# Reordering the prologue of a 1-core kernel: matmuls of zeros at the start, another order of first loads, weight splits and refills at other places

### Which function is being tuned?

```python
def _attn_ref(q, k, v):                      # q, k, v: 4 x 8 heads x 576 x 64
    q_d, k_d, v_d = means over 4 neighbours   # 144 rows each
    out_d = sm_attn(q_d, k_d, v_d)
    out_up = np.repeat(out_d, factor, axis=2)
    mask = np.abs(pos[:, None] - pos[None, :]) < factor
    scores = np.where(mask, scale * np.matmul(q, k.transpose(0, 1, 3, 2)), -1000000000.0)
    ...                                       # softmax, times v
    return out_up + out_local

def _moe_ref(x, w1, w2, w3, w_out):           # d_model 512, d_ff 1024
    a = x @ w1
    b = x @ w2
    h = a * b @ w3
    return h @ w_out

def _moe2_ref(x, w1, w2, w3, w_out):          # d_model 512, d_ff 768
    h = np.maximum(np.maximum(x @ w1, x @ w2), x @ w3)
    return h @ w_out
```

### What was edited?

Before its first job TensorE issues 12 matmuls over a piece of `gate` that VectorE has set to zero, into bank 7. The mask is loaded ahead of piece 2, pieces 3 to 5 ahead of `v_down`, pieces 6 and 7 ahead of `v_win`; `q` and `k` of unit 0 stay at the front. Step 0 of the product is issued by terms over four banks, each term with its own wait. The splits of the pieces of the first eight steps have positions four lower (9 ahead of their step and not 5); the reloads of their slots come at 15 behind the split and not 1.5. The low part of the first `w3` piece is taken by VectorE and not by GpSimd, with a semaphore of its own.

```diff
--- before.py
+++ after.py
@@ -46,6 +46,12 @@
 W3O = 2 * F1 * DM
 PIECES = 5 * F1
 SLOTS = 12
+WARM = 12
+
+EARLY = 1
+
+
+AHEAD, REFILL = 9, 15
 ATT = 6104
 
 
@@ -136,7 +142,7 @@
 
     out = []
     for k in range(F1):
-        out += [(4 * k - 5, ("SPLIT", 2 * k)), (4 * k - 4.9, ("SPLIT", 2 * k + 1))]
+        out += [(4 * k - AHEAD, ("SPLIT", 2 * k)), (4 * k - AHEAD + 0.1, ("SPLIT", 2 * k + 1))]
         out += [(25 + 1.55 * k, ("SPLIT", 2 * F1 + k))]
     for n in range(2 * F1):
         out.append((max(37.4 + 1.5 * n, 4 * n + 4.6), ("SPLIT", 3 * F1 + n)))
@@ -145,7 +151,7 @@
 
 def loads():
 
-    out = [(at + 1.5, ("PIECE", step[1] + SLOTS)) for at, step in weight_splits() if step[1] + SLOTS < PIECES]
+    out = [(at + (REFILL if step[1] < 2 * F1 else 1.5), ("PIECE", step[1] + SLOTS)) for at, step in weight_splits() if step[1] + SLOTS < PIECES]
     for u in range(1, UNITS):
         out += [(position("load_qk", u - 1), ("QK", u)), (position("load_v4", u - 1), ("V4", u)),
                 (position("load_v", u - 1), ("V", u))]
@@ -384,7 +390,7 @@
 
 
         stage_a = [xy[:, T * (i // 3) + S + 512 * (i % 3):T * (i // 3) + S + 512 * (i % 3 + 1)] for i in range(SLOTS)]
-        const_in = sem("const_in")
+        const_in, zeros_made = sem("const_in"), sem("zeros_made")
         qk_in = sem("qk_in")
         v_in, v4_in = sem("v_in"), sem("v4_in")
         wa_in = [sem(f"wa_in{i}") for i in range(SLOTS)]
@@ -394,7 +400,7 @@
         out_stored = [sem(f"out_stored{i}") for i in range(JP)]
 
         w_out_hi, w_out_lo = sem("w_out_hi"), sem("w_out_lo")
-        w3_hi, w3_lo = sem("w3_hi"), sem("w3_lo")
+        w3_hi, w3_lo, w3_lo_early = sem("w3_hi"), sem("w3_lo"), sem("w3_lo_early")
         w12_hi, w12_lo = sem("w12_hi"), sem("w12_lo")
         w3o_step, w3o_hi, w3o_lo = sem("w3o_step"), sem("w3o_hi"), sem("w3o_lo")
 
@@ -425,6 +431,13 @@
             if value > 0:
                 eng.wait_ge(semaphore, value)
 
+        def wait_w3(eng, m):
+
+            if m < EARLY:
+                eng.wait_ge(w3_lo_early, m + 1)
+            else:
+                eng.wait_ge(w3_lo, m - EARLY + 1)
+
         def w3_tile(m):
             return w12_half[:, :, m, :]
 
@@ -494,7 +507,7 @@
                     if kind == "w_out":
                         sp.wait_ge(w_out_lo, n + 1)
                     elif kind == "w3":
-                        sp.wait_ge(w3_lo, n + 1)
+                        wait_w3(sp, n)
                     else:
                         sp.wait_ge(w12_lo, n + 1)
                 sp.dma_start(stage_a[m % SLOTS], wa[m]).then_inc(wa_in[m % SLOTS], 16)
@@ -502,16 +515,14 @@
             load_qk(0)
             load_piece(0)
             load_piece(1)
-            load_piece(2)
             sp.dma_start(mask, mask_in).then_inc(const_in, 16)
-            load_piece(3)
+            for m in range(2, 6):
+                load_piece(m)
             load_v4(0)
-            load_piece(4)
-            load_piece(5)
             sp.dma_start(ident, ident_in).then_inc(const_in, 16)
-            load_v(0)
             load_piece(6)
             load_piece(7)
+            load_v(0)
             for m in range(8, SLOTS):
                 load_piece(m)
             run = {"PIECE": load_piece, "QK": load_qk, "V4": load_v4, "V": load_v}
@@ -634,10 +645,30 @@
                                        start=kt == 0, stop=kt == 1)
                 mm.then_inc(down_filled, 1)
 
+            def first_product(i):
+
+                if i:
+                    return
+                high, both = (lambda i: w3_tile(0)[:, 0, P * i:P * (i + 1)]), w_out_tile(0)
+                pe.wait_ge(w_out_hi, 1)
+                pe.wait_ge(w3_hi, 1)
+                for i in range(4):
+                    pe.matmul(bank(i), high(i), both[:, 0], start=True, stop=False)
+                pe.wait_ge(w_out_lo, 1)
+                for i in range(4):
+                    pe.matmul(bank(i), high(i), both[:, 1], start=False, stop=False)
+                wait_w3(pe, 0)
+                for i in range(4):
+                    pe.matmul(bank(i), w3_tile(0)[:, 1, P * i:P * (i + 1)], both[:, 0], start=False,
+                              stop=False).then_inc(w3o_step, 1)
+
             def product(half, k, i):
                 m = F1 * half + k
+                if m == 0:
+                    first_product(i)
+                    return
                 if i == 0:
-                    pe.wait_ge(w3_lo, m + 1)
+                    wait_w3(pe, m)
                     if half == 0:
                         pe.wait_ge(w_out_lo, k + 1)
                 if half == 1 and k == 0:
@@ -683,6 +714,10 @@
                     if part == 3:
                         mm.then_inc(mlp_done, 1)
 
+
+            pe.wait_ge(zeros_made, 1)
+            for i in range(WARM):
+                pe.matmul(bank(7)[:, 0:P], gate[:, 0, 0:P], gate[:, 0, 0:P], start=True, stop=True)
             for step in in_order(pieces_of_product(), parts_of_mlp(), unit_jobs("STV")):
                 if step[0] == "W3O":
                     product(*step[1:])
@@ -858,11 +893,16 @@
                     add = dve.tensor_tensor(b21, b21, b11, ALU.subtract)
                 add.then_inc(y_made, 1)
 
-            run = {"qk_sum": qk_sum, "down_max": down_max, "local_max": local_max, "scale_down": scale_down,
+            def early_low(m):
+                dve.wait_ge(w3_hi, m + 1)
+                low(w3_tile(m)[:, 1, :], stage_a[2 * m + 1], w3_tile(m)[:, 0, :]).then_inc(w3_lo_early, 1)
+
+            dve.memset(gate[:, 0, 0:P], 0.0).then_inc(zeros_made, 1)
+            run = {"EARLY_LOW": early_low, "qk_sum": qk_sum, "down_max": down_max, "local_max": local_max, "scale_down": scale_down,
                    "scale_local": scale_local, "x_out": x_out, "W3O_OUT": product_low,
                    "H": gate_product, "COMBINE": combine, "LOW_WB": low_wb, "T": lambda i, kp: make_y(0, i, kp)}
             for step in in_order(unit_jobs(["qk_sum", "down_max", "local_max", "scale_down", "scale_local", "x_out"]),
-                                 product_out(), after_parts("H"),
+                                 product_out(), after_parts("H"), [(-2, ("EARLY_LOW", 0))],
                                  [(at, ("COMBINE", n)) for n, at in enumerate(preparations(0.5))],
                                  [(at, ("LOW_WB", n)) for n, at in enumerate(preparations(2.1))],
                                  [x for x in first_activations(0.2) if x[1][0] == "T"]):
@@ -1181,7 +1221,9 @@
 
             run = {"v_sum": v_sum, "SPLIT": split_w, "SPLIT_X": split_x, "H": h_low,
                    "E": lambda e, kp: split_y(0, e, kp)}
-            for step in in_order(unit_jobs(["v_sum"]), weight_splits(), x_splits(), after_parts("H"),
+            of_vector = [("SPLIT", 2 * m + 1) for m in range(EARLY)]
+            for step in in_order(unit_jobs(["v_sum"]), [x for x in weight_splits() if x[1] not in of_vector],
+                                 x_splits(), after_parts("H"),
                                  [x for x in first_activations(0.4) if x[1][0] == "E"]):
                 run[step[0]](*step[1:])
             for p in range(SUPER * FP):
```

### What does the profiler show before the change?

The page is one execution under the profiler, slowest core; times in us unless marked ns, Lnnn a source line. Parts: engine busy times, 40 slices in busy tenths (PEclk is TensorE's granted clock), DMA queues, the critical chain, the costliest instruction groups (busy, mean ns, idle before and its releaser), DMA issues.

```text
span 694.4 us, 15733 instructions
## 1 busy us (share of the span) xinstructions
PE 681.3 (98%) x6632; PEld 605.8 (87%) x6632; DVE 377.5 (54%) x705; ACT 243.6 (35%) x514; POOL 264.7 (38%) x241
## 2 busy tenths in 40 slices
PE   5999999999999999999999999999999999999998
PEld 4777788888888888888888999999999999999997
DVE  3455554424445345435665416576675667756673
ACT  5365423322233223345666434122331223412231
POOL 5799522430234302340223029133580334903341
PEclk9999999999999999999999999999999999999999
DMA  9875131212222222028999765876499764897632
GB/s 308 272 238 157 60 96 59 77 53 69 78 78 69 65 75 77 25 95 308 337 321 317 272 212 233 265 226 256 146 334 377 233 252 168 305 380 253 227 122 91
DMA packets 43798, 131.73 MB, mean 190 GB/s; under 512 B 4944, under 2 KB 8272, under 8 KB 42960
## 3 DMA queue, kind: packets, MB, share of 16 engines
q1 hardware_dynamic: 43728, 130.73, 54.7%
HBM read 103.97 MB, written 26.74 MB: 188 GB/s over the span
## 4 chain that ended last, share of the span: by engine, by line
PE 93%; POOL 3%; DMA 2%; DVE 1%; issue 0%; ACT 0%; SPq 0%; DVEq 0%
PE psum L585 29%; PE psum L587 28%; PE psum L586 28%; PE psum L624 2%; PE psum L602 2%; PE psum L595 2%; POOL second_split L1147 2%; DMA attention<-qk 2%; PE psum L612 1%; PE psum L633 1%; DMA xy<-wa 1%; POOL weights_split L1147 1%; POOL product_split L1147 0%; POOL h_split L1147 0%; DVE sums L899 0%
## 5 line engine op out<-in xcount | busy, mean ns | idle before, releaser
L585 PE MATMUL psum<-second_split,weights_split 128*128 128x384 f32 x402 | 135.0, 336 | 1.4 <-POOL second_split L1147 0.8
L586 PE MATMUL psum<-second_split,weights_split 128*128 128x384 f32 x402 | 134.3, 334 | 0.0
L587 PE MATMUL psum<-second_split,weights_split 128*128 128x384 f32 x402 | 134.3, 334 | 0.0
L1147 POOL TENSOR_TENSOR h_split<-gate,h_split 128x512 fp32r<-128x512 f32 (+1 forms) x40 | 47.2, 1179 | 223.7 <-ACT h_split L993 223.7
L1147 POOL TENSOR_TENSOR second_split<-xy,second_split 128x384 fp32r<-128x384 f32 x75 | 82.0, 1121 | 127.9 <-ACT second_split L993 127.9
L585 PE MATMUL psum<-x_split,weights_split 128*128 128x512 f32 (+1 forms) x320 | 120.8, 377 | 0.0
L587 PE MATMUL psum<-x_split,weights_split 128*128 128x512 f32 (+1 forms) x320 | 118.0, 369 | 0.0
L586 PE MATMUL psum<-x_split,weights_split 128*128 128x512 f32 (+1 forms) x320 | 117.9, 368 | 0.0
L585 PEld LDWEIGHTS psum<-second_split,weights_split 128*128 128x128 f32 x402 | 75.4, 188 | 3.4 <-DVE sums L899 1.5
L586 PEld LDWEIGHTS psum<-second_split,weights_split 128*128 128x128 f32 x402 | 75.5, 188 | 0.0
L587 PEld LDWEIGHTS psum<-second_split,weights_split 128*128 128x128 f32 x402 | 75.5, 188 | 0.0
(11 more groups left out here) (101 smaller groups left out, 1151.7 us busy)
## 6 DMA issues: line engine op xcount, KB each, us to landing
weights_split<-weights_stream SPq DMA_DIRECT2D x39, 768.0 KB, 5.2
weights_split<-weights_stream SPq DMA_DIRECT2D x54, 512.0 KB, 4.8
weights_stream<-attention SPq DMA_DIRECT2D x48, 256.0 KB, 3.0
xy<-wa SPq DMA_DIRECT2D x40, 256.0 KB, 5.4
attention<-qk SPq DMA_DIRECT2D x16, 576.0 KB, 4.6
weights_stream<-attention SPq DMA_DIRECT2D x24, 384.0 KB, 3.1
weights_split<-weights_stream SPq DMA_DIRECT2D x6, 1152.0 KB, 5.1
attention<-v_win SPq DMA_DIRECT2D x16, 384.0 KB, 3.6
```

The costliest lines, as they stand in the source:

```text
L585: pe.matmul(out, lhs[:, 0], rhs[:, 0], start=first, stop=False, skip_group_check=read_between)
L586: pe.matmul(out, lhs[:, 0], rhs[:, 1], start=False, stop=False, skip_group_check=read_between)
L587: return pe.matmul(out, lhs[:, 1], rhs[:, 0], start=False, stop=last, skip_group_check=read_between)
L1147: return pool.tensor_tensor(out, full, high.bitcast(F32), ALU.subtract)
```

### How long did it take before?

| | before |
|---|---|
| median of 3 runs | 696.52 us (696.2 to 697.1) |
| the profiled execution | 696.18 us |
| its span | 694.4 us |
| TensorE (PE) busy | 681.3 us, 98% |
| VectorE (DVE) busy | 377.5 us, 54% |
| ScalarE (ACT) busy | 243.6 us, 35% |
| GpSimd (POOL) busy | 264.7 us, 38% |
| PE busy in 0 to 6 us | 0.00 us |
| PE busy in 6 to 40 us | 31.29 us (5.96 + 4.62 + 6.00 + 5.04 + 9.67) |
| PE busy in 40 to 400 us | 359.98 us |
| granted clock of PE, every stretch | 1.00 |

### Did it help?

Change in run time: -0.47%.

| | before | after |
|---|---|---|
| median | 696.81 us of 6 (695.75 to 698.05) | 693.16 us of 6 (692.23 to 693.86) |
| ratio, 95% interval | | 0.9953 (0.9941 to 0.9965) |
| profiled execution, its span | 696.18 us, 694.4 us | 692.93 us, 691.1 us |
| PE idle before its first work | 6.04 us | 1.05 us (then the zeros) |
| start of step 2 | 17.08 us | 14.31 us |

What follows compares the result with a forecast made beforehand. TensorE was taken to bound the kernel; 1.9 (step 2) + 0.9 (second scores and values) + 0.3 (before 40 us) = 3.1 us, less 0.2 for new small waits, gave 693.6 us, range 692.5 to 695.2.

Steps and rivals of the forecast that it cites:

- TensorE bounds the kernel, so what the prologue saves reaches the end: From 40 to 400 us TensorE stands still for only 0.02 us, so savings in the first 40 us should last.
- The real gain is the split of step 2, 1.9 us: Product step 2: with splits four positions earlier GpSimd is ready at 13.4, so it starts at 15.15, not 17.08 us.
- the 0.2 that I had left for new small waits: Deduction of 0.2 us from the summed gain of 3.1 us, for small waits the change might newly cause.
- The reloads delayed the second q and k, 0.9 us: Second scores: reloads no longer ahead of the second q and k, so idle time there and at the values goes, 0.9 us.
- the 0.3 us that I counted at the values: Idle time at the values expected to go, counted within the 0.9 us for the second scores and values.
- Another 0.3 us may go before 40 us: Rest of the first 40 us: a further 0.3 us of TensorE's loss may go.
- Zeros give back most of 1.35 us, but not all counts: First scores and product matmuls: zeros ahead recover most of 1.35 us, but TensorE then waits some 0.7 us for the transposes.
- The way to the other side: Steps 6 to 15: later reloads starve ScalarE and GpSimd of weights, TensorE waits 5 us, 698.5 us; chance of slower 0.04.

### Why was the prediction right?

I forecast 693.6 us and 692.5 to 695.2; it took 693.16. The main cause of the gain is where two kinds of jobs stand in the engines' orders: the splits of the weights and the reloads of their slots. With the weight splits put back to five pieces ahead, and all else of the change kept, the kernel took 696.67 us, a ratio of 1.0000 to the kernel before; 1.6 us of this is a fall of TensorE's clock, which six of ten executions had. With the reloads alone put back to their old places it took 695.35, a ratio of 0.9985. With nothing but these two places changed in the kernel before it took 694.44 (0.9973), and TensorE started the fourth scores 2.8 us earlier than before, where the whole change starts them 4.3 us earlier (53.64 and not 57.95 us).

**"TensorE bounds the kernel, so what the prologue saves reaches the end": held.** A lead (how much earlier TensorE starts the same work) of 4.3 us at 54 us was still 4.4 us at 501. It fell to 3.3 us by 590 in the traced execution, where TensorE stood 0.89 us because output stores landed late. With two thirds of the stores left out of both kernels they took 695.75 and 692.19 us; the 3.6 us between them are close to the 3.3 (by the plain medians 3.65) with the stores, and in these two traces the lead of 4.1 us is kept to the end. Late stores are thus a cost of both.

**"The real gain is the split of step 2, 1.9 us": the mechanism held.** In the kernel before, ScalarE waited 2.77 us with the exponentials of the first unit, and its split for step 2 of the product stood behind them; GpSimd and TensorE (1.38 us) waited in turn. Now step 2 starts at 14.31 us and not 17.08, 2.8 us earlier. I had 15.15. Of the 0.84 us between, 0.60 are the start of the transposes, at 13.71 us and not 14.31, because I took the identity to land at 11.63 as before and VectorE had it at 10.97. That looks like scatter and not like the change's doing: in the seven other traces it was there at 10.74 to 11.74, in the kernel before without two thirds of its stores at 10.92. The other 0.24 I lost by adding up durations: step 2 starts 0.60 us behind the transposes and not 0.84, as matmuls overlap. In the pair of traces without the stores step 2 starts 1.8 us earlier (14.58 and 16.38), so 2.8 is the larger of two readings. Half a microsecond of it went again, more than the 0.2 that I had left for new small waits: GpSimd's low part for step 3 was ready only near 17.45 us, and the first values gain 2.3 us.

**"The reloads delayed the second q and k, 0.9 us": the mechanism held, the size did not.** From the first values to the second scores TensorE took 4.65 us before and 4.01 in the change, 0.64 us less: the wait of 0.58 us went, and the 0.3 us that I counted at the values did not, since those matmuls start 0.32 us behind the one ahead of them in both kernels. With the reloads alone put back VectorE's sums move from 20.10 to 22.00 us and the second scores from 22.42 to 24.17, more than 0.64, as TensorE by then comes there 2.3 us earlier than in the kernel before. In the traced execution matmuls at half pace follow that wait. The load was issued behind four more reloads there, and came later. By the Trainium skill, "DMA: Bandwidth & Descriptors", section "Queues, rings and completion order", each DMA engine consumes descriptors in ring order, though completions may overtake; the landing 1.9 us later agrees.

**"Another 0.3 us may go before 40 us": the term that was mis-sized, 1.4 us.** The stretch from the second transposes to the second values takes 6.90 us and not 7.82, 0.9 us less. I had read the loss from busy times (9.67 us of 10 from 30 to 40 us). But matmuls of 0.39 us start 0.23 us apart, so a pause of 0.37 us between starts shows as 0.20 idle or as nothing. Two pauses and the slow first matmuls behind them make 0.88 us. They belong to the place of the splits: with the splits put back the stretch takes 7.81 us, with the reloads put back 6.90. Another 0.5 us is a pause in the second scores of the kernel before that the profile calls "issue". It is there in both traces of that kernel (0.38 and 0.91 us) and in neither of the changed one, but kernels with some parts of the change have such pauses too, at other places, and what causes them is open.

**"Zeros give back most of 1.35 us, but not all counts": held.** With the zeros alone left out the first scores take 1.71 us and the transposes start 1.35 us later, but the second scores only 0.8 us; the time was 693.97 us, 0.5 us more by the ratios and 0.8 by the medians, which is not clear of noise. The zeros themselves are not the same in every execution: where they took 5.49 us and not 5.01 the first scores began 0.43 us later, and the first values, in the trace without the stores, only 0.03 us later (18.44), since the wait for GpSimd ahead of step 3 takes it up.

**The way to the other side did not happen.** From 30 to 60 us TensorE was busy all the time. The reloads come fifteen positions behind their splits, which is 9.5 later than before and not fifteen, as the splits stand earlier; they still come in time.

The forecast of 2.9 us (1.9 + 0.9 + 0.3 less 0.2) thus met a measured 3.3, but its terms were off: the traced lead is 2.8 - 0.5 + 0.6 + 1.4 = 4.3 us. That the forecast time fits so well is in part luck: terms too small in the prologue stood against a lead that the medians do not show in full. The traced executions differ by 4.1 us of span without the stores where the medians differ by 3.6, and the traced one of the changed kernel there was the fastest of its six, so about half a microsecond is what one execution differs from another; what takes the remaining few tenths between 4.3 and 3.6 is not settled.

### What carries over to other kernels?

When an engine issues its jobs in a fixed order, ask of every job that feeds the bottleneck which job stands ahead of it and what that one waits for: here a wait of ScalarE for VectorE, 2.77 us in the kernel before and 3.65 with the splits alone put back, passed through GpSimd to TensorE, which then stood 1.38 and 1.84 us. Both pieces could have been split long before: the changed kernel copies them at 8.50 and 9.58 us and not at 13.81 and 14.33. The same holds of a DMA queue: a reload that is not yet needed should not be issued ahead of a load that is. For pipelined matmuls read losses from the distances of their starts, not from idle or busy time, and before giving a late difference of two traces a cause, take the suspect out of both kernels. A second trace of the same prologue told here which part of a lead was the change (the lead at step 2 was 2.8 us in one pair of traces and 1.8 in the other).

### What did the runs show of the hardware?

A wait of TensorE costs more than itself when its clock falls. With the splits put back an idle time of 1.84 us was followed within half a microsecond by eight starts 0.40 to 0.43 us apart and not 0.23, at a granted clock of 0.57 for 4 us, which added 1.6 us. Six of the ten executions of this kernel have a mean granted clock of 0.998 and took 696.59 to 697.18 us, the four at 1.000 took 695.05 to 695.46. With the two places alone an idle time of 1.96 us at 520 us was followed by 0.57 too, matmuls of 384 columns 0.32 us apart and not 0.17. With the reloads put back 1.48 and then 0.35 us of idle time among short matmuls were followed by 0.55. After 1.38 us ahead of step 2 in the kernel before nothing fell, nor after the pauses of 0.71 and 0.91 us in the traces without the zeros and of the kernel before without its stores. These matmuls run at one of two paces, 1.2 and 2.4 GHz. The Trainium skill, "TensorE: Matmul & The Clock Gate", section "What's actually happening", says that the clock gate has only these two states; the distances between starts agree.

At the start of the program the granted clock in the profile is 1.00 while the pace is the slow one: in the kernel before it says 1.00 from 8 to 10 us, with matmuls of 512 columns starting at 9.41 and 9.84 us, 0.43 us apart. There the distances between starts must be read, not the clock.
